# A fused retention, gated feed-forward and routed-experts kernel: gate logits of two groups moved from TensorE to VectorE, second products ended one block later, one program block in place of two

### What does this kernel compute?

```
x = retention(q, k, v)                      # [2304, 512]
x = ((x @ w_a) * (x @ w_b)) @ w_out         # 512 -> 1536 -> 512
logits = x @ w_gate + modality_bias[modality_id]      # [2304, 8]
e = argmax(logits);  gate = softmax(logits)[e]
out = gate * (relu(x @ w1[e]) @ w2[e])      # 512 -> 1024 -> 512, rows of one expert together
```

### Which lines change?

- **Logits of groups 0 and 1** are summed on VectorE. The gate weights are broadcast to all partitions as `wg_all` (a DMA of POOL's queue, after the last row of retention). In each of the eight middle steps of the next group (f = 2 to 9) VectorE makes one expert's logits for the six tiles: two operations of 128x512 ahead of the second `product`, four after `split_down`. `gates` of that group come in step 10. Group 2 keeps transposes and logits on TensorE.
- **The last block's `down`** of a group is made in the next group's first step, each half behind an `ab` half, and the banks are copied out between that step's other work. `down` of the second step waits for each bank's copy.
- A second buffer `x2_odd` holds the rows of group 1; the row stores have a semaphore each.
- **The last group** (`last_group`) alternates, tile by tile, second products, transposes and logits; the logits go to bank 6.
- **The groups are unrolled**, and the last two steps of a group stand outside its hardware loop.
- **One program block** in place of two; VectorE's three constant casts of `slots` come before the wait for the counts.
- **Fillers** on TensorE: 6 matmuls of 128x512 bf16 before the counts, 30 after them, 22 after the slots' table, 7 before the last `down`.
- **Experts:** POOL gathers tile 1 before it waits for the plan; tile 1 is unrolled too; quarters 2 and 3 of the first expert are split within tile 0, behind the next tile's rows, on ScalarE and on VectorE; the values that the last `down` needs are loaded in tile 1.

The core of the diff:

```diff
+GATING = 6
+PLACING = 30
+ENDING = 7
+GATHERING = 22
...
     def after_rows(eng, g):
-        if isinstance(g, int):
-            wait(eng, s_row, 16 * g)
-        else:
-            with eng.If(g > 0):
-                eng.wait_ge(s_row, 16 * g)
-                eng.sem_inc(s_past, 1)
+        if g >= 2:
+            eng.wait_ge(s_row[g - 2], 16)
...
+        pool.wait_ge(s_xl, ALL)
+        pool.dma_start(wg_all[:, :, :], w_gate.partition_broadcast(P)).then_inc(s_wga, 16)
...
+        def dots(g, e, tiles):
+            for i in tiles:
+                dve.scalar_tensor_tensor(unread[:, i, :], rows_of(g)[:, i, 0:DM], 1.0,
+                                         wg_all[:, :, bass.ds(e, 1)].rearrange("p d o -> p (d o)"), ALU.mult, ALU.mult,
+                                         accum_out=dotted[:, i, bass.ds(e, 1)]).then_inc(s_dot, 1)
...
                 product(Fi, par, 0, opening)
                 low(Fi, par, 0)
-                if where == "first" and not first:
-                    finish_transposed(g - 1)
-                next_block(dve, split_up, Fi, Fp, par, opening)
+                if ending:
+                    finish_tile(g - 1, 1)
+                next_block(split_up, Fi, Fp, par, opening)
+                if dotting:
+                    dve.wait_ge(s_wga, 16)
+                    dve.wait_ge(s_x2a, 3 * g)
+                    dve.wait_ge(s_x2d, 3 * g)
+                    dve.wait_ge(s_dot, TILES * (E * (g - 1) + f - 2) + 1)
+                    dots(g - 1, f - 2, range(2))
                 product(Fi, par, 1, opening)
                 low(Fi, par, 1)
                 if not opening:
                     split_down(Fi, Fp, par, skip)
+                if ending:
+                    finish_tile(g - 1, 3)
+                    finish_tile(g - 1, 5)
+                if dotting:
+                    dots(g - 1, f - 2, range(2, TILES))
+                if opening:
+                    setup()
+                if where == "gates" and not first:
+                    gates(g - 1)
...
+        def last_group(g):
+            Fi = FB * g + FB - 1
+            pe.wait_ge(s_small, 48)
+            pe.wait_ge(s_oh, Fi + 1)
+            pe.wait_ge(s_ol, Fi + 1)
+            for i in range(TILES + 4):
+                if i < TILES:
+                    pe.wait_ge(s_hl, 2 * Fi + i // (TILES // 2) + 1)
+                    down_tile(1, i, False, True)
+                if 2 <= i < TILES + 2:
+                    transposed_tile(g, i - 2)
+                if i >= 4:
+                    pe.wait_ge(s_x2td if i % 2 else s_x2ta, (i - 4) // 2 + 1)
+                    last = logits_tile(g, i - 4)
+            last.then_inc(s_lg, 1)
...
+            def free(i):
+                pe.wait_ge(s_x2d if i % 2 else s_x2a, 3 * (g - 1) + i // 2 + 1)
             def step(Fi, Fp, par, where, f):
+                opening, ending = where == "second", where == "first"
+                claim = free if opening and not first else None
+                ab(Fi, Fp, par, 0, g, False)
+                down(Fi - 1, 1 - par, 0, opening, ending, claim)
+                ab(Fi, Fp, par, 1, g, False)
+                down(Fi - 1, 1 - par, 1, opening, ending, claim)
...
+        pe.wait_ge(s_const, 3 + 2 * TILES)
+        busy(GATING, ones[:, :])
         pe.wait_ge(s_one, GROUPS)
...
         last.then_inc(s_cnt, 1)
+        busy(PLACING, ones[:, :])
...
-    with nc.Block() as block:
-        @block.gpsimd
-            store_rows(pool, GROUPS - 1, x2, x2_rows, s_row)
+    @block.gpsimd
+    def _(pool):
+        pool.wait_ge(s_cnt, 1)
...
         gather(0)
-            pool.wait_ge(s_plan, 1)
-            total = tile_count(pool)
-            gather(1)
+        gather(1)
+        pool.wait_ge(s_plan, 1)
+        total = tile_count(pool)
...
+        for _ in range(GATHERING):
+            still = onehot[:, 0:P // E, :].rearrange("p i e -> p (i e)")
+            pe.matmul(bank[7][:, :], still, still.unsqueeze(1).broadcast_to([P, 4, P]), start=True, stop=True)
         rows_transposed(0)
...
+        for _ in range(ENDING):
+            still = onehot[:, 0:P // E, :].rearrange("p i e -> p (i e)")
+            pe.matmul(bank[7][:, :], still, still.unsqueeze(1).broadcast_to([P, 4, P]), start=True, stop=True)
+        down(*at_end)
```

More of the change, by code:

```diff
@@ L953, in logits, with busy @@
             last.then_inc(s_lg, 1)
+        def busy(times, what):
+            for _ in range(times):
+                pe.matmul(bank[7][:, :], what, what.unsqueeze(1).broadcast_to([P, 4, P]), start=True, stop=True)
         def emit(g, first):
             def free(i):
-                if not first:
-                    if i == 5:
-                        pe.wait_ge(s_lgc, g)
+                pe.wait_ge(s_x2d if i % 2 else s_x2a, 3 * (g - 1) + i // 2 + 1)
             def step(Fi, Fp, par, where, f):
-                skip = first and where == "first"
@@ L964, in step @@
[L964 removed]
+                if first and where == "first":
                     pe.wait_ge(s_xl, ALL)
[L967 to L976 removed]
@@ L977, in step @@
[L977 to L987 removed]
+                    ab(Fi, Fp, par, 1, g, True)
@@ new lines, in _, with split, rows_high, body @@
+    @block.scalar
+    def _(act):
+        def split(expert, n):
+            act.wait_ge(s_quarter[n], 16 * expert + 16)
+            act.activation(wh[:, bass.ds(expert & 1, 1), n, :].rearrange("p o f -> p (o f)"),
+                           expert_raw[:, n, :], ACT.Copy).then_inc(s_wh, 1)
+        def rows_high(t):
+            act.wait_ge(s_xt, t + 1)
+            wait(act, s_h, 2 * t)
+            act.activation(xTh[:, :], ps_x[:, :], ACT.Copy).then_inc(s_xh, 1)
+        def body(t):
+            act.wait_ge(s_h, 2 * t + 1)
+            wait(act, s_ht, 2 * t)
+            act.activation(hid[0][:, :], ps_h[0][:, :], ACT.Relu).then_inc(s_ha, 1)
+            with act.If(t + 1 < total):
+                rows_high(t + 1)
+            if isinstance(t, int):
+                for n in range(2, QUARTERS):
+                    split(0, n)
+            wait(act, s_ymm, t)
+            for half in range(2):
+                act.wait_ge(s_ht, 2 * t + 1 + half)
+                act.activation(hTh[half][:, :], ps_hT[half][:, :], ACT.Copy).then_inc(s_hth, 1)
+            next_expert(act, t, split)
+        for n in range(2):
+            split(0, n)
+        rows_high(0)
+        act.wait_ge(s_plan, 1)
+        total = tile_count(act)
+        each_tile(act, total, body)
```

600 lines of the change are left out of this document (290 added, 310 removed).

### What did one profiled run look like?

The page is one execution under the profiler, slowest core; times in us unless marked ns, Lnnn a source line. Parts: engine busy times, 40 slices in busy tenths (PEclk is TensorE's granted clock), DMA queues, the critical chain, the costliest instruction groups (busy, mean ns, idle before and its releaser), DMA issues. The chain is left out here.

```text
span 864.7 us, 16044 instructions
## 1 busy us (share of the span) xinstructions
PE 821.5 (95%) x5094; PEld 729.2 (84%) x5095; DVE 328.4 (38%) x648; ACT 237.2 (27%) x427; POOL 88.1 (10%) x125
## 2 busy tenths in 40 slices
PE   8999999999999999999999999981799999999994
PEld 5888999999999999998999999971688888888883
DVE  3565533333343333333423333237544222534221
ACT  2334323222232323232323222212323111331110
POOL 3642000000000000000000000002111221122110
PEclk9999999999998999999999999975799999999998
DMA  9993221221214122212321221005832211111100
GB/s 215 235 250 57 62 61 49 73 73 44 65 44 141 37 73 73 61 48 73 110 65 44 73 73 48 0 1 198 302 134 96 86 41 43 36 49 37 37 24 13
DMA packets 101627, 70.11 MB, mean 81 GB/s; under 512 B 46174, under 2 KB 87262, under 8 KB 101600
## 3 DMA queue, kind: packets, MB, share of 16 engines
q1 hardware_dynamic: 82256, 51.44, 21.4%
q0 software_dynamic: 4240, 14.23, 4.7%
q10 hardware_dynamic: 15104, 4.07, 2.4%
HBM read 60.51 MB, written 9.74 MB: 81 GB/s over the span
## 5 line engine op out<-in xcount | busy, mean ns | idle before, releaser
L917 PE MATMUL wide<-xh,wh 128*128 (+1 forms) x568 | 192.1, 338 | 0.0
L917 PE MATMUL wide<-xl,wh 128*128 (+1 forms) x568 | 191.8, 338 | 0.0
L917 PE MATMUL wide<-xh,wl 128*128 (+1 forms) x568 | 191.4, 337 | 0.0
L804 DVE TENSOR_TENSOR hid<-wide,a_sb 128x384 f32<-128x384 f32 x71 | 39.6, 558 | 224.8 <-PE wide L917 140.5
L917 PEld LDWEIGHTS wide<-xh,wh 128*128 128x128 f32 x568 | 107.9, 190 | 2.7
L917 PEld LDWEIGHTS wide<-xl,wh 128*128 128x128 f32 x568 | 107.9, 190 | 2.7
L917 PEld LDWEIGHTS wide<-xh,wl 128*128 128x128 f32 x568 | 107.8, 190 | 0.0
L933 PE MATMUL bank<-wh,hh 128*128 128x512 f32 x216 | 86.0, 398 | 1.9 <-DVE wl L792 1.4
L933 PE MATMUL bank<-wh,hl 128*128 128x512 f32 x216 | 85.5, 396 | 0.0
L933 PE MATMUL bank<-wl,hh 128*128 128x512 f32 x216 | 85.0, 394 | 0.0
L715 ACT ACTIVATE hh<-hid 128x384 fp32r<-128x384 f32 x72 | 37.9, 526 | 167.5 <-DVE hid L804 167.5
(11 more groups left out here) (181 smaller groups left out, 1054.3 us busy)
## 6 DMA issues: line engine op xcount, KB each, us to landing
expert_raw<-in_moe_w_dram SPq DMA_DIRECT2D x12, 1024.0 KB, 6.2
raw<-in_moe_w_a_dram SPq DMA_DIRECT2D x36, 256.0 KB, 3.2
raw<-in_moe_w_b_dram SPq DMA_DIRECT2D x36, 256.0 KB, 3.6
raw<-in_moe_w_out_dram SPq DMA_DIRECT2D x36, 256.0 KB, 2.6
x_rows<-x POOLq DMA_DIRECT2D x3, 1548.0 KB, 6.1
q_nat<-in_q_dram SPq DMA_DIRECT2D x16, 256.0 KB, 5.4
k_nat<-in_k_dram SPq DMA_DIRECT2D x28, 128.0 KB, 4.6
v_nat<-in_v_dram ACTq DMA_DIRECT2D x22, 128.0 KB, 4.5
```

Source lines behind the costliest of these rows:

```text
L804: dve.tensor_tensor(hid[half][:, :], ps[:, 0:HALF], a_sb[half][:, :], ALU.mult).then_inc(s_hid, 1)
L917: last = pe.matmul(ps[:, 0:HALF], w[par][m][:, P * t:P * t + P], x[:, t, cols], start=(k0 == 0), stop=(k0 == 3 * KD - 1))
```

### How fast was the old version?

| | us |
|---|---|
| median of 3 runs (868.48 to 871.93) | 870.01 |
| the profiled execution | 866.78 |
| its span, first to last instruction | 864.7 |
| TensorE busy | 821.5 |
| VectorE busy | 328.4 |
| ScalarE busy | 237.2 |
| POOL busy | 88.1 |

### Faster or slower?

Faster: a run takes 4.4% less time than it did.

The changed kernel takes 830.7 us (median of 4 runs, 830.2 to 834.0) against 869.3 us for the kernel before (866.3 to 871.9): a ratio of 0.956, 95% interval 0.953 to 0.959. Forecast were 834 us and a range of 826 to 850. The profiled execution's span went from 864.7 to 828.3 us, 36.4 us less, where the sum had 36.2. The 834 had 3.2 us in it for the distance of the median from the profiled execution. Now that distance is 0.6 us, which is most of the difference from 830.7.

A forecast was written before the change was run, and what follows sets the result against it. TensorE, busy in 95% of the span, was taken as the bound; gains of 22.0, 5.0, 6.9 and 2.3 sum to 36.2 us, so 866.8 becomes 830.6, plus 3.2 for the median: 834 us, range 826 to 850.

The forecast's parts named there:

- Group changes: Two group changes: TensorE's transposes 5.1, logits 11.6, half-clock stretches 3.9 and late waits 1.4 go, 22.0 us gained.
- The 1.4 for late waits: Both earlier group ends: the wait for `wl`, 0.69 us at the last group and like there, is covered.
- The sums: Six VectorE operations of 128x512 per middle step, 1.0 us each (bounds 0.69 and 1.4), at no price.
- the cover of 1.09 us: Middle steps: VectorE has 6.5 us free, so six sums cost nothing up to 1.09 us each.
- the 3.4 us of slack: Middle steps: VectorE may run up to 3.4 us late before TensorE, which stands behind it, loses time.
- The half-throughput rule of the Trainium skill: Sums with two non-bf16 sources at half throughput: about 1.2 us each, 840 to 843 us; VectorE-bound rival, chance 0.13.
- Last group: Alternating second products, transposes and logits per tile gains 4.4 us (bounds 3 and 5.1), block end 0.6: 5.0 us.
- The rival that all of them run at half clock: Fillers too long, at 1.2 GHz throughout: 0.9, 5 and 1.5 us come back, late logits 1.5; 843 us, chance 0.08.
- Expert start: First expert tiles: earlier second gather and faster `up(0)`, `up(1)` and transposes, less splits and fillers, gain 6.9 us.
- The gather's 4.5: Second gather no longer waits for the plan: 4.5 of TensorE's 4.96 us wait is gained.
- 0.5 lost: Quarters 2 and 3 split behind tile 1's rows, ahead of hTl, delay `down(0)` by 0.5 us.
- End: Last `down`: its two scalar loads made early, seven fillers ending in time, 2.3 us gained.

The follow-up runs named there:

- dots_dense: Changed kernel with VectorE's sums reading 512 adjacent gate weights in place of every eighth; 833.5 us against 830.7.
- dots7: Changed kernel with a seventh sum, its result unused, in each of the 16 middle steps; 843.5 us against 830.7.
- in_turn: Changed kernel with the last group's second products, transposes and logits one after the other; 834.9 us against 830.7.
- group_part: Changed kernel with the edits behind the last group undone, joined block kept; 842.5 us, ratio 0.968 to the kernel before.
- gathering0: Changed kernel without the 22 fillers between the slots' table and the first gathered rows; 832.6 us against 830.7.
- splits_first: Changed kernel with the first expert's quarters 2 and 3 split ahead of tile 0 again; 836.1 us against 830.7.

### Why was the prediction right?

**Group changes, 22.0 forecast, 22.6 measured.** Transposes, logits and the half-clock stretches are gone, and both windows of the two changes are at clock 1.00. Against the second profile of the kernel before it would be 25.8, so a forecast within 0.6 us is closer than that kernel repeats itself. The 1.4 for late waits took "like size" for 0.69 us at both changes; the profile has 0.69 at 402.20 and 0.55 at 239.53, so 1.2. One late wait for `wl` is left, at 542.14 in the last group, where I had counted its like as covered only at the group changes.

**The sums: forecast 1.0 us each, measured 1.11.** The term was mis-sized by a tenth and lies above the cover of 1.09 us on which the forecast stood, so what hung on it held by luck of size. The rest of a step, put at 6.0 us, was mis-sized the other way: in the step shown six sums take 6.66 us and all else 5.89, together 12.55. dots_dense shows how near the edge that is. The first `hid` of each of the eight steps stands at the same time in both kernels (203.05 us after the first `ab` product in the step shown, there with 1.31 us of idle ahead of it), and the second is 0.2 to 0.4 us later with the slow sums. So no lateness is carried from step to step, and next to nothing of the 3.4 us of slack is used. The bound and the slack are borne out by dots7: a step is 1.17 us too long, eight of them less 3.4 are 6.0 a group, and 5.8 and 5.6 were lost. The half-throughput rule of the Trainium skill, weighed there, gave 1.2 us and would have cost 6 to 9.

**Last group, 5.0 forecast, 5.8 measured, partly for a wrong reason.** The step that failed reads "Second products, transposes and logits now alternate per tile ... that is 5.0, if the copies keep up". In the profiled execution of in_turn the alternation gives 0.7 us, and group_part has 5.0 without it. What pays in these profiles is that the logits run at 2.4 GHz, 5.6 us for 8.8. By its other executions the alternation may also be what keeps the clock up more often; the 4.2 us between the medians leave that open.

**Fillers.** "Six during the gates take 1.3 to 2.6 us ... up to 0.9 late" is what in_turn and gathering0 show. The rival that all of them run at half clock didn't come in any profile: in the changed kernel's the 30 took 6.6 us and ended 1.4 us before the hot columns.

**Expert start, 6.9 forecast, 9.0 measured with the way there.** `up(0)` was put at 7.0 us between 5.6 and 8.3, and took 5.7: the 22 fillers ran at half clock until about 572, and the clock was up when it began and stayed up. That is luck of this execution, worth some 0.9 us up to the first y; in seven of the nine profiles with these fillers it took about the 7.0 of the forecast. The gather's 4.5 held (0.47 us of stall left of 4.96). The step "0.5 lost" to the splits failed: nothing of it shows ahead of `down(0)`, which starts at 592.67, straight behind the transposes.

**End, 2.3 forecast, 0.3 measured.** The step "Seven fillers take 1.5 us from 847.2 and end in time" failed: TensorE first stands idle for 1.31 us, and the fillers then run until 814.4, 1.7 us after hTl's first half. I put the idle down to the loop's six turns whose condition is false (it is built for 25 tiles, and there are 19); no run changed that bound. The last `down` starts 3.67 us after the start of the transposes, where it was 4.31, so 0.6 us came, and 0.3 were lost behind it.

**Not foreseen: 1.4 us lost in retention.** In the changed kernel's profile the clock was at 1.2 GHz for part of the first 20 us. Between the first `t_dec` transposes and the `qk` products behind them the same work took 4.72 us at clock 0.64 (11.59 to 16.31), where the kernel before took 3.04 at 1.00. Windows of 10 to 20 us, changed kernel and kernel before:

```profile
10.00:20.00 10.00, 8.41 (x78) 6.04 (x79) 4.37 (x12) 1.64 (x4) 4.33 (x5) 0.83 1.27 233
```

```profile
10.00:20.00 10.00, 8.48 (x101) 6.37 (x98) 3.81 (x12) 3.81 (x9) 4.28 (x5) 1.00 1.29 234
```

No instruction of that stretch was changed; its buffers lie at other addresses and other code follows it. It is not one execution's chance: both profiles of the kernel before have clock 1.00 in this window and reach the first `ab` by 96.7, and all twelve of changed kernels have 0.83 or 0.66 and reach it between 97.7 and 99.5. TensorE's idle in the 4 us ahead of the half clock is no larger than before (2.7 us in both profiles). Why stays open.

So a total within 0.2 us of the sum hides errors of +0.6, +0.8, +2.1, -2.0 and -1.4. That they cancel is luck.

### What carries over to other kernels?

Work moved off a bound engine is free only up to the idle of the engine that takes it, within one period and with the waits on a third engine counted in: here 12.55 - 5.9 = 6.7 us for six operations, and a seventh in each of the 16 steps cost 12.8 us at once. Price a strided operand as an operation of its own; here its step of eight elements alone took 0.49 of 1.17 us.

A gap on the critical engine often has two causes in a row. Gather early and splits late bring 6.4 and 5.4 us if either is undone, not half of it. Before fillers are put in, run the kernel without them, and look at more than one profile: here all 65 came out even, and the clock that they were to hold fell in seven of nine profiles.

### What did the runs show of the hardware?

- A sum of 128x512 with an accumulated result takes 0.69 us on VectorE from two dense float32 sources and 1.17 us when one steps by eight elements; the readout takes 0.08 to 0.10 us and is hidden.
- The clock can fall while TensorE is issuing products. Of nine profiles with the 22 fillers, six had it at 2.4 GHz ahead of the first expert's products, up since about 6 us or more, and it fell between 0.2 us before and 1 us after they began; in dots_dense it fell 2 to 3 us ahead of them. In the two in which it held (changed kernel, splits_first) it had come up 4 to 5 us before them.
- The clock doesn't fall at a fixed point of the same instruction stream. Of ten profiles with the alternating last group, whose instructions are alike up to there but for VectorE's sums, it held through the logits in nine and fell during them in one (gathering0: its last 24 records took 4.46 us where the changed kernel's took 2.74). One execution's clock is worth about 2 us in such a tail.
- Behind a loop built for six tiles more than there are, TensorE stood idle for 1.31 us before its next matmul. That the six false turns are the cause is not shown.
